# The last block's output scatters without a wait for one another, 124 lanes each

### What is the reference?

```python
def _moe_ref(x, w_gate, w_noise, noise, w1, w2):
    ...
    for e in range(E):
        for k in range(2):
            mask = top2[:, k] == e
            if not mask.any():
                continue
            h = np.maximum(x[mask] @ w1[e], 0.0)
            out[mask] += top2_w[mask, k, None] * (h @ w2[e])
    return out.astype(np.float32)
```

### Which lines change?

In the last block the scatters are issued by `tail_scatter`: it waits for its tile alone, moves lanes 0 to 123, and counts on one of two semaphores, by the parity of the tile. From tile 2 of that block on, the scaling into `ys` waits on the semaphore of its own buffer; the tiles 0 and 1 wait until all earlier blocks have been added. At the end SyncE waits for both semaphores. Inside one block all real rows are of one expert, so that each row of `out` stands at most once in it.

```diff
@@ semaphores
         y_added = sem("y_added")
+        tail_added = [sem(f"tail_added{i}") for i in range(2)]
@@ SyncE, end of the kernel
-            sp.wait_ge(y_added, C_ADD + 16 * BT * (2 * pairs + 2))
+            sp.wait_ge(y_added, C_ADD + 16 * BT * (2 * pairs + 1))
             sp.sem_inc(sp_passed, 1)
+            for i in range(2):
+                sp.wait_ge(tail_added[i], 16 * len(range(i, BT, 2)))
@@ VectorE, block_of
-                    dve.wait_ge(y_added, C_ADD + 16 * (g - 1))
+                    if last and t >= 2:
+                        dve.wait_ge(tail_added[t % 2], 16 * (t // 2))
+                    else:
+                        dve.wait_ge(y_added, C_ADD + 16 * (BT * b if last else g - 1))
                     V.tensor_scalar(ys[(i + t) % 2][:, :], po[:, (i + t) % 2, :], wrow[:, t, bass.ds(e, 1)], None, ALU.mult)\
                         .then_inc(y_done, 1)
@@ GpSimd
+            def tail_scatter(g, t, i):
+                pool.wait_ge(y_done, C_Y + g + 1)
+                pool.sem_inc(pool_passed, 1)
+                nc.gpsimd.indirect_dma_start(out=out, out_offset=bass.IndirectOffsetOnAxis(ap=iscat[0:ROWS, t:t + 1], axis=0),
+                                             in_=ys[i][0:ROWS, :], in_offset=None, compute_op=ALU.add,
+                                             bounds_check=N + P - 1, oob_is_err=True).then_inc(tail_added[t % 2], 16)
+
@@ GpSimd, block_of
-                    scatter(BT * b + t, iscat[:, t:t + 1], (i + t) % 2)
+                    if ahead:
+                        scatter(BT * b + t, iscat[:, t:t + 1], (i + t) % 2)
+                    else:
+                        tail_scatter(BT * b + t, t, (i + t) % 2)
```

### What does the profiler show before the change?

One profiled execution on the slowest core, in us unless ns is written; L12 is line 12 of the kernel. 1 busy time (PEld: TensorE's weight loads), 2 busy tenths in 40 slices (PEclk: granted clock), 3 DMA queues, 4 the chain that ended last, 5 costly groups with the idle time before them and its releaser, 6 DMA issues.

```text
span 774.0 us, 18731 instructions
## 1 busy us (share of the span) xinstructions
PE 742.0 (96%) x6538; PEld 602.0 (78%) x6538; DVE 507.9 (66%) x1258; ACT 393.6 (51%) x844; POOL 389.2 (50%) x440
## 2 busy tenths in 40 slices
PE   5797999999999999999999999999999999999995
PEld 2345777777677666888898998998998988988984
DVE  6998898898899798895538347347266265274210
ACT  5997888888888787514324133233232242242200
POOL 0008999899899785026633334334424423423412
PEclk9998999999999999999999999999999999999998
DMA  7876443353353365309865754845835925934223
GB/s 164 213 229 173 114 137 103 104 169 104 106 163 105 90 178 195 92 3 275 209 206 103 167 175 95 199 128 107 243 83 95 285 54 104 264 80 70 43 28 41
DMA packets 70248, 106.37 MB, mean 137 GB/s; under 512 B 15904, under 2 KB 40224, under 8 KB 70176
## 3 DMA queue, kind: packets, MB, share of 16 engines
q1 hardware_dynamic: 58880, 82.42, 37.0%
q0 software_dynamic: 10720, 22.72, 15.7%
q10 hardware_dynamic: 576, 0.29, 0.2%
HBM read 66.38 MB, written 20.53 MB: 112 GB/s over the span
## 4 chain that ended last, share of the span: by engine, by line
PE 81%; DVE 4%; DMA 3%; issue 2%; ACT 1%; POOL 0%; POOLq 0%; DVEq 0%; ACTq 0%
PE ps L822 27%; PE po L839 25%; PE po L734 11%; PE ps L652 9%; PE pt L679 6%; DMA out_rows<-ys,iscat 3%; PE pt L693 1%; PE pt L666 1%; ACT work L1429 1%; DVE ohlo L1126 1%; DVE ns L1002 1%; DMA xg<-x_rows,rowi 0%; DMA xg<-x_rows,igath 0%; DVE hT L1159 0%; DVE wlo L1034 0%
## 5 line engine op out<-in xcount | busy, mean ns | idle before, releaser
L839 PE MATMUL po<-whi,hT 128*128 128x512 f32 (+1 forms) x640 | 157.1, 395 | 0.1
L822 PE MATMUL ps<-xT,whi 128*128 128x310 f32 (+1 forms) x960 | 156.6, 304 | 0.2 <-ACT xT L1564 0.2
L1706 POOL DMA_INDIRECT out_rows<-ys,iscat x35 | 66.1, 1888 | 166.1 <-DMA out_rows<-ys,iscat 98.4
L822 PEld LDWEIGHTS ps<-xT,whi 128*128 128x128 f32 x960 | 142.0, 189 | 1.1 <-issue 0.4
L839 PEld LDWEIGHTS po<-whi,hT 128*128 128x128 f32 (+1 forms) x640 | 119.6, 188 | 27.5 <-DVE hT L1159 0.6
L1333 DVE SCALAR_TENSOR_TENSOR hT<-ps,hT 128x310 fp32r<-128x310 f32 x112 | 53.9, 481 | 131.7 <-ACT hT L1582 131.7
L1582 ACT ACTIVATE hT<-ps 128x310 fp32r<-128x310 f32 x112 | 48.2, 430 | 162.5 <-PE ps L822 162.5
L1651 POOL TENSOR_SCALAR work<-work,rcp 128x576 f32<-128x576 f32 (+1 forms) x160 | 117.6, 744 | 20.2 <-DVE rcp L1015 19.3
L1002 DVE CUSTOM_DVE_ANT_0 ns<-ps,slab 128x576 f32<-128x576 f32 (+1 forms) x160 | 119.8, 750 | 7.6 <-PE ps L652 6.0
L1429 ACT ACTIVATE work<-ns,nmax 128x576 f32<-128x576 f32 (+1 forms) x160 | 123.1, 770 | 2.7 <-DVE nmax L1002 2.6
L734 PE MATMUL po<-work,vs 128*64 128x288 f32 x640 | 98.2, 421 | 0.1
(11 more groups left out here) (185 smaller groups left out, 1060.2 us busy)
## 6 DMA issues: line engine op xcount, KB each, us to landing
wraw<-in_mw SPq DMA_DIRECT2D x40, 512.0 KB, 9.2
wraw<-in_mw SPq DMA_DIRECT2D x96, 128.0 KB, 4.4
slab<-work SPq DMA_DIRECT2D x33, 288.0 KB, 3.7
qraw<-in_qT SPq DMA_DIRECT2D x64, 144.0 KB, 2.8
xgb<-xg SPq DMA_DIRECT2D x120, 64.0 KB
vs<-in_v SPq DMA_DIRECT2D x32, 160.0 KB, 2.5
out_rows<-zeros SPq DMA_DIRECT2D x32, 152.0 KB
kraw<-in_kT SPq DMA_DIRECT2D x64, 72.0 KB, 2.4
```

What stands on the lines that cost most here:

```text
L822: mm = nc.tensor.matmul(ps[n % 4 // 2][:, n % 2, 0:w], w1s[i][pw][:, c, f * P:(f + 1) * P], x[px][:, c, :], start=j == 0 and c == 0, stop= ...
L839: mm = nc.tensor.matmul(po[0:m, (i + t) % 2, :], hT[px][:, at:at + m], w2s[i][pw][:, c, :], start=j == 0 and c == 0, stop=j == 2 and c == ...
L1706: nc.gpsimd.indirect_dma_start(out=out, out_offset=bass.IndirectOffsetOnAxis(ap=index, axis=0), in_=ys[i][:, :], in_offset=None, compute_o ...
```

### What were the times without the change?

| | |
|---|---|
| median of 3 runs | 777.41 us (776.64 to 779.88) |
| profiled execution | 776.22 us |
| its span | 774.0 us |
| PE busy | 742.0 us (96%) |
| DVE busy | 507.9 us (66%) |
| ACT busy | 393.6 us (51%) |
| POOL busy | 389.2 us (50%) |
| scatters `out_rows<-ys,iscat` (L1706), 35 of them | 66.1 us busy, 166.1 us idle before them |
| chain that ended last | PE 81%, DVE 4%, DMA 3%, issue 2% |

### Faster or slower?

The kernel now needs 0.72% more time.

Six runs of each kernel:

| | before | after |
|---|---|---|
| median | 778.12 us | 783.43 us |
| lowest to highest | 776.64 to 779.88 us | 781.68 to 784.11 us |
| ratio of the runs | | 1.0072, interval 1.0057 to 1.0088 |
| span of the profiled execution | 774.0 us | 781.5 us |
| first scaling of the last block to the end | 31.23 us | 37.09 us |

What follows compares the result with a forecast made beforehand. The prediction took TensorE to set the pace in the last block, a tile every 5.56 us. Removing the 1.16 us lag, with perhaps 0.1 us less transfer and a smaller cost for one more wait, gave 777.4 - 1.2 = 776.2 us, range 775.2 to 786.0.

Steps and rivals of the forecast that it cites:

- what the removed waits are worth: Last block: without waiting for the previous landing, the last scatter starts at 766.60 instead of 767.76, saving 1.16 us.
- four lanes fewer of 128 may save 0.1 us of transfer: Last block's scatters: moving four lanes fewer of 128 may save 0.1 us of transfer.
- the likeliest case: Last block's scatters: rows stay evenly spread over the DMA engines, taken as somewhat likelier, giving 776.2 us.
- the scatters hardly overlap: Last block: landings of 4.91 us against 5.56 us a tile, so neither contention nor the two y buffers add a wait.
- the rival: Last block: 124 rows on 4 engines, landings 10.4 us, y buffers bind, 6.3 us longer, 783.7 us; chance 0.40 slower.
- the two cases: Last block's scatters: even spread over the engines, 776.2 us, or 4 engines with 31 rows each, 783.7 us.

### Why was the prediction wrong?

The main cause of the measured slowdown is that a scatter of 124 rows is spread over 4 DMA engines instead of 16, so that its landing takes 10.1 us instead of 4.9 us. With the waits of the change and all 128 lanes the kernel took 776.15 us against 777.95 before (ratio 0.9975, interval 0.9962 to 0.9987); with the old waits and 124 lanes in the last block it took 804.16 us. The change as made took 783.43 us against 778.12.

- **Right: what the removed waits are worth.** The prediction held that each scatter started 0.93 us after the landing of the one before it, fell behind TensorE, and would start 1.16 us earlier at the end without that wait. With 128 lanes and the new waits, the last scatter started 0.86 us after its scaling instead of 2.07 us, 1.21 us earlier, and the stretch from the block's first scaling to the end went from 31.23 to 29.83 us, 1.40 us less.
- **Wrong: the step that four lanes fewer of 128 may save 0.1 us of transfer.** It was taken as the likeliest case that the rows stay evenly spread over 16 engines. In the kernel before, GpSimd issues no transfer of another lane count, so its trace could not decide this. In the last scatter the DMA engines were 0.26 busy after the change and up to 0.84 before it, and the landing was 10.1 us against 4.9: this term is +5.2 us a landing instead of -0.1. The last landing lies on the path in full, and it alone costs 5.16 us of the 7.26 us by which the changed kernel's stretch is longer than the same kernel's with 128 lanes.
- **Wrong: the step that the scatters hardly overlap, so that the two buffers between VectorE and the scatters add no wait.** That followed from landings of 4.9 us under a tile time of 5.56. A scaling needs the buffer of the scatter two tiles back, so it has to wait once a landing takes more than about 8.9 us. With 128 lanes tile 2 was scaled 10.96 us after tile 0; in the changed kernel the scatter of tile 0 starts 1.82 us after its scaling began, and 0.21 us lie between its landing and the scaling of tile 2, which leaves 8.93 us. At 9.9 to 10.2 us the buffers bind: the scalings of tiles 2, 3 and 4 waited for a DMA to end, and the path became scatter 0, scaling 2, scatter 2, scaling 4, scatter 4. That moved the last scaling by 1.97 us and no more.
- **Right in mechanism, and nearer in size than its terms: the rival.** The prediction's other case, with a chance of 0.40 on slower, said 4 engines with 31 rows each, landings of 10.4 us, the buffers binding, and 783.7 us. The landings were 10.1 us and the kernel 783.43 us. In part that closeness is luck: the rival said 6.3 us slower and it was 5.3, on a kernel before that measured 778.12 us in six runs and not 777.4; and two errors in its path partly cancel: each of its three landings was 0.2 to 0.5 us too long, and each of its two steps from a landing to the next scatter too short, with 1.66 us where 1.95 were measured. What failed was the choice between the two cases. The measured time lies inside the stated range only because the range was drawn wide enough for both.
- **It goes by a divisor of the lane count, not by the rows moved.** With other lane counts in the changed kernel, at the price of real rows left out, 112 lanes landed in 4.6 us, 113 lanes in 25.2 us and 120 lanes in 4.9 us; their counts of packets are those of 16, 1 and 15 engines, and the times were 774.59, 827.85 and 776.56 us.

The Trainium skill, page "DMA: Bandwidth & Descriptors", section "Why a DMA increments its semaphore by 16 and not by 1", states that the count of engines is the largest number up to 16 that divides the outer sizes, with an exception for some direct copies from GpSimd. The runs agree for these indirect, accumulating scatters: 113, 124, 120 and 112 lanes behave as 1, 4, 15 and 16 engines, and the exception did not show.

That the two scatters in flight disturb each other was the other explanation, and it doesn't hold: with the old waits, and so without any overlap, the 124-lane scatters took 10.0 to 10.5 us, with the new waits and overlap 9.9 to 10.2 us.

### What carries over to other kernels?

Before cutting the lanes of an indirect DMA to the useful ones, look for the largest divisor up to 16 of the new count: here 124 instead of 128 doubled the landing, and 113 instead of 112 made it more than five times as long. Where lanes must not be written, it was cheaper to keep 128 and let a bound drop their rows than to shorten the transfer to 124. A longer landing costs little where nothing waits for it. The last one before the end costs all of its extra time (5.16 us here). With two buffers the others cost only what goes beyond two tile times less the scaling and the handovers, about 8.9 us here, and that came to 1.97 us in all. Where the scatters wait for one another, every one of the five is paid, and the same landings cost 26 us.

### What did the runs show of the hardware that was not expected?

A spread over fewer engines costs GpSimd time as well. In these runs a scatter had (lanes x 16 / engines) + 16 packets, with the count of engines by the divisor: 144 for 128 lanes, 512 for 124 (4 engines), 1,824 for 113 (1 engine), though the bytes are nearly the same. GpSimd's part grew with it: 1.55, 2.21 and 4.34 us, or about 1.7 ns for each packet more; that the packets are the reason was not tested apart. The cost of a row more on an engine is not constant: counted to the landing it is 0.23 us between 8 and 31 rows and 0.18 us between 31 and 113. GpSimd's longer part is in these figures; without it they are about 0.20 and 0.16 us.

In the 113-lane kernel a buffer wait reached TensorE. After 11.79 us of idleness it started again at a granted clock of 0.50, which is 1.2 GHz, and eight matmuls took 3.75 us where the eight before the idle time took 2.00. Timeline of TensorE in that kernel, and the busy times from 770 to 776 us with the granted clock third from the end:

```profile
757.68 2.00 PE L842 MATMUL po<-whi,hT 128*128 128x512 f32 x8
771.48 3.75 PE L842 MATMUL po<-whi,hT 128*128 128x512 f32 x8 [11.79 <-DVE ys L1357]
...
770.00:776.00 6.00, 4.52 (x11) 3.63 (x12) 0.75 (x1) 0.00 (x0) 3.26 (x1) 0.50 0.08 12
```

In the changed kernel with 124 lanes TensorE had no such gap.
